# Attention values loaded once and spread on the chip, with two heads taken in one operation

### What does this kernel compute?

```python
B, H, S, D = 4, 8, 768, 64           # chunk, left, right, memory = 32, 16, 8, 8
for c in range(S // 32):
    q_c = q[:, :, 32 * c:32 * c + 32]
    band = slice(max(0, 32 * c - 16), min(S, 32 * c + 40))
    k_full = concatenate([mem_k, k[:, :, band]], axis=2)
    v_full = concatenate([mem_v, v[:, :, band]], axis=2)
    a = softmax(scale * (q_c @ k_full.T))
    out[:, :, 32 * c:32 * c + 32] = a @ v_full
x = out.reshape(3072, 512)
x = soft_moe(x, phi, w1, w2)          # 8 experts of 4 slots, 512 -> 1024 -> 512
y = (s * relu(x @ w_in) ** 2 + b) @ w_out
```

### Which lines change?

The values of a unit come as two arrays of 40 rows, one for each head: 32 rows with 25 blocks of 65 columns, and 8 memory rows of which 24 blocks are loaded. Four loads take the place of one. GpSimd then copies 24 rows, moved by one block, from partitions 0 (64) to partitions 32 (96); TensorE waits for these copies. The scores of a chunk are laid 80 columns apart in PSUM. VectorE takes the maximum of both heads in one operation and the subtraction in four that put the probabilities in the new order of rows; the normalisation takes both heads at once, and so does the exponential on ScalarE.

```diff
-                sp.dma_start(v_win[:, n % NV], v[n]).then_inc(v_loaded[n % NV], 16)
+                for a in range(2):
+                    sp.dma_start(v_win[a * WIN:a * WIN + CHUNK, n % NV], v[n, a, 0:CHUNK]).then_inc(v_loaded[n % NV], 16)
+                for a in range(2):
+                    sp.dma_start(v_win[(a + 1) * WIN - MEM:(a + 1) * WIN, n % NV, 0:NCH * VC], v[n, a, CHUNK:CHUNK + MEM, 0:NCH * VC]
+                                 ).then_inc(v_loaded[n % NV], 16)
...
             pool.wait_ge(ident_ready, 4 + NF + GROUPS)
+            for n in range(UNITS):
+                pool.wait_ge(v_loaded[n % NV], 64 * (n // NV) + 64)
+                for a in range(2):
+                    if n or a:
+                        pool.wait_ge(v_spread, 2 * n + a)
+                    nc.gpsimd.tensor_copy(v_win[a * WIN + CHUNK:a * WIN + CHUNK + NEXT, n % NV, 0:NCH * VC],
+                                          v_win[a * WIN:a * WIN + NEXT, n % NV, VC:(NCH + 1) * VC]
+                                          ).then_inc(v_spread, 1)
+
+            pool.wait_ge(v_spread, 2 * UNITS)
             nc.gpsimd.memset(slotT[:], 0.0).then_inc(slotT_cleared, 1)
...
-            def exps(n, a):
-                act.wait_ge(shifted, 2 * n + a + 1)
-                part = prob[:, :, a * WIN:(a + 1) * WIN]
-                nc.scalar.activation(part, part, ACT.Exp, scale=SCALE).then_inc(probs_ready, 1)
+            def exps(n):
+                act.wait_ge(shifted, 4 * n + 4)
+                nc.scalar.activation(prob[:], prob[:], ACT.Exp, scale=SCALE).then_inc(probs_ready, 2)
...
                 if n + 1 < UNITS:
-                    exps(n + 1, 0)
+                    exps(n + 1)
                 if n >= 1:
                     xT_copy(n - 1, 0)
                 if 1 <= n < UNITS:
                     xT_copy(n - 1, 1)
-                if n + 1 < UNITS:
-                    exps(n + 1, 1)
...
-            def softmax(n, a):
-
-                sv = bank[SB[a]][:, 0:NT * WIN].rearrange("p (t c) -> p t c", c=WIN)
+            def softmax(n):
+
+                steps = pair[SB[0] // 2][:, :, 0:2 * NT * STEP].rearrange("p a (t k c) -> p a t k c", k=2, c=STEP)
+                sv = pair[SB[0] // 2][:, :, 0:2 * NT * STEP].rearrange("p a (t c) -> p a t c", c=2 * STEP)[:, :, :, 0:WIN]
                 dve.wait_ge(scores_made, 2 * n + 2)
-                nc.vector.tensor_reduce(smax[:, a], sv, X, ALU.max).then_inc(max_ready, 1)
-                dve.wait_ge(max_ready, 2 * n + a + 1)
-                nc.vector.tensor_tensor(prob[:, :, a * WIN:(a + 1) * WIN], sv,
-                                        smax[:, a].unsqueeze(2).to_broadcast([P, NT, WIN]), ALU.subtract
-                                        ).then_inc(shifted, 1)
+                nc.vector.tensor_reduce(smax[:], sv, X, ALU.max).then_inc(max_ready, 1)
+                dve.wait_ge(max_ready, n + 1)
+                for a in range(2):
+                    lanes = prob[:, :, a * WIN:(a + 1) * WIN].rearrange("p t (k c) -> p t k c", k=2)
+                    low = smax[:, a].unsqueeze(2).unsqueeze(3)
+                    nc.vector.tensor_tensor(lanes[:, :, :, 0:NEXT], steps[:, a, :, :, 0:NEXT],
+                                            low.to_broadcast([P, NT, 2, NEXT]), ALU.subtract).then_inc(shifted, 1)
+                    nc.vector.tensor_tensor(lanes[:, :, :, NEXT:CHUNK],
+                                            steps[:, a, :, 0, NEXT:STEP].rearrange("p t (k c) -> p t k c", k=2),
+                                            low.to_broadcast([P, NT, 2, MEM]), ALU.subtract).then_inc(shifted, 1)
...
-                nc.vector.tensor_tensor(own(n)[:, :, a * D:(a + 1) * D], ov[:, :, 0:D],
-                                        orec[:, a].unsqueeze(2).to_broadcast([P, NT, D]), ALU.mult
-                                        ).then_inc(x_ready, 1)
+                nc.vector.tensor_scalar(osum[:], ov[:, :, :, D], EPS, None, ALU.add).then_inc(osum_ready, 1)
+                dve.wait_ge(osum_ready, 2 * n + 1)
+                nc.vector.reciprocal(orec[:], osum[:]).then_inc(osum_ready, 1)
+                dve.wait_ge(osum_ready, 2 * n + 2)
+                nc.vector.tensor_tensor(own(n).rearrange("p t (a c) -> p a t c", a=2), ov[:, :, :, 0:D],
+                                        orec[:].unsqueeze(3).to_broadcast([P, 2, NT, D]), ALU.mult
+                                        ).then_inc(x_ready, 2)
...
-                x_transposes(n - 1, 1, (v_loaded[0], 16 * m + 16))
+                x_transposes(n - 1, 1, (v_spread, 4 * m + 2))
...
-                x_transposes(n - 1, 0, (v_loaded[1], 16 * m + 16))
+                x_transposes(n - 1, 0, (v_spread, 4 * m + 4))
```

More of the change, by code:

```diff
@@ L22, in build @@
     BAND = LEFT + CHUNK + RIGHT
-    WIN = v.shape[1] // 2
-    MEM = WIN - BAND
-    NCH = v.shape[2] // (D + 1)
+    MEM = v.shape[2] - CHUNK
+    WIN = BAND + MEM
+    NCH = v.shape[3] // (D + 1) - 1
+    NEXT = WIN - CHUNK - MEM
     S = NCH * CHUNK
@@ L53, in build @@
     assert FK == HP and B == EXP // 2 and WIN == 64 and 2 * D == P and SLOTS * 4 == P and NF == 2 and NT == 6
-    assert GTOK == 2 * P and v.shape[2] == NCH * VC and QK == S + NCH * STEP + WIN - STEP
+    assert GTOK == 2 * P and NEXT == 24 and QK == S + NCH * STEP + WIN - STEP
     out_t = out.rearrange("(n t p) c -> n t p c", t=TT, p=P)
@@ L107, in build @@
     a[0] = max(a[0], region + 4 * SLOT // 2)
-    v_win = sb("v_win", [P, NV, NCH * VC], base=a)
+    v_win = sb("v_win", [P, NV, (NCH + 1) * VC], base=a)
     prob = sb("prob", [P, NT, P], base=a)
@@ L165, in build @@
     with ctx:
-        bank = [ctx.enter_context(nc.psum_tensor(f"bank{i}", [P, 512], F32)) for i in range(8)]
+        pair = [ctx.enter_context(nc.psum_tensor(f"pair{i}", [P, 2, 512], F32)) for i in range(4)]
+        bank = [pair[i // 2][:, i % 2] for i in range(8)]
         def sem(name):
@@ L173, in build @@
         qk_loaded = [sem(f"qk_loaded{i}") for i in range(NQ)]
-        v_loaded = [sem(f"v_loaded{i}") for i in range(NV)]
+        v_loaded, v_spread = [sem(f"v_loaded{i}") for i in range(NV)], sem("v_spread")
         scores_made, max_ready = sem("scores_made"), sem("max_ready")
@@ L351, in _ @@
             act.wait_ge(stats_set, 2)
-            exps(0, 0)
-            exps(0, 1)
+            exps(0)
             for n in range(UNITS + 1):
@@ L443, in normalise @@
-            def normalise(n, a):
-                ov = bank[OB[a]][:, 0:NT * VC].rearrange("p (t c) -> p t c", c=VC)
+                nc.vector.tensor_reduce(smax[:], sv, X, ALU.max).then_inc(max_ready, 1)
[8 more added lines that the diff above has]
+                                            low.to_broadcast([P, NT, 2, MEM]), ALU.subtract).then_inc(shifted, 1)
@@ L446, in normalise @@
+            def normalise(n):
+                ov = pair[OB[0] // 2][:, :, 0:NT * VC].rearrange("p a (t c) -> p a t c", c=VC)
                 dve.wait_ge(attn_made, 2 * n + 2)
-                if a == 0 and n >= 1:
+                if n >= 1:
                     dve.wait_ge(xt_made, 2 * n)
-                if a == 0 and n >= 2:
+                if n >= 2:
                     dve.wait_ge(x_kept, n - 1)
-                nc.vector.tensor_scalar(osum[:, a].unsqueeze(2), ov[:, :, D:VC], EPS, None, ALU.add
-                                        ).then_inc(osum_ready, 1)
@@ L453, in normalise @@
-                dve.wait_ge(osum_ready, 4 * n + 2 * a + 1)
-                nc.vector.reciprocal(orec[:, a], osum[:, a]).then_inc(osum_ready, 1)
-                dve.wait_ge(osum_ready, 4 * n + 2 * a + 2)
-                nc.vector.tensor_tensor(own(n)[:, :, a * D:(a + 1) * D], ov[:, :, 0:D],
-                                        orec[:, a].unsqueeze(2).to_broadcast([P, NT, D]), ALU.mult
-                                        ).then_inc(x_ready, 1)
+                nc.vector.tensor_scalar(osum[:], ov[:, :, :, D], EPS, None, ALU.add).then_inc(osum_ready, 1)
@@ L530, in _ @@
             nc.vector.memset(orec[:, 1], 0.0).then_inc(comb_lo, 2)
-            softmax(0, 0)
-            softmax(0, 1)
+            softmax(0)
             for n in range(UNITS + 1):
@@ L541, in _ @@
                 if n + 1 < UNITS:
-                    softmax(n + 1, 0)
-                    softmax(n + 1, 1)
+                    softmax(n + 1)
                 if u == 1 and b >= 0:
@@ L547, in _ @@
                 if n < UNITS:
-                    normalise(n, 0)
-                    normalise(n, 1)
+                    normalise(n)
                 if u == 2 and b >= 0:
@@ L708, in scores @@
                     for a in range(2):
-                        last = nc.tensor.matmul(bank[SB[a]][g * CHUNK:(g + 1) * CHUNK, t * WIN:(t + 1) * WIN],
+                        last = nc.tensor.matmul(bank[SB[a]][g * CHUNK:(g + 1) * CHUNK, t * 2 * STEP:t * 2 * STEP + WIN],
                                                 query(u, a, c * CHUNK, CHUNK), keys(u, a, c), start=True, stop=True)
@@ L1019, in _lay_out @@
```

(6 more changed lines are left out.)

### What does the profiler show before the change?

One profiled execution on the slowest core, in us unless ns is written; L12 is line 12 of the kernel. 1 busy time (PEld: TensorE's weight loads), 2 busy tenths in 40 slices (PEclk: granted clock), 3 DMA queues, 4 the chain that ended last, 5 costly groups with the idle time before them and its releaser, 6 DMA issues.

```text
span 476.4 us, 12214 instructions
## 1 busy us (share of the span) xinstructions
PE 432.9 (91%) x5151; PEld 324.0 (68%) x5151; DVE 261.7 (55%) x502; ACT 199.6 (42%) x365; POOL 2.8 (1%) x14
## 2 busy tenths in 40 slices
PE   2687788878999859999799999999999999999996
PEld 2555565656633327888588888888888888888885
DVE  2367777867521058886644464446444644464443
ACT  2256464646221137555334444444444444444441
POOL 2000000000000000000000000000000000000000
PEclk9899999999999887999999999999999999999999
DMA  7889999999889990000200020002000200020002
GB/s 290 310 335 418 419 417 418 419 420 429 354 329 422 422 410 6 2 1 1 89 0 1 0 89 0 0 0 88 0 0 0 88 0 0 0 87 2 0 1 88
DMA packets 13508, 75.71 MB, mean 159 GB/s; under 512 B 2224, under 2 KB 2224, under 8 KB 9392
## 3 DMA queue, kind: packets, MB, share of 16 engines
q1 hardware_dynamic: 13488, 75.44, 39.1%
HBM read 69.14 MB, written 6.29 MB: 158 GB/s over the span
## 4 chain that ended last, share of the span: by engine, by line
PE 79%; DMA 12%; DVE 4%; issue 3%; ACT 2%; SPq 0%; DVEq 0%; ACTq 0%
PE bank L961 19%; PE bank L962 19%; PE bank L963 19%; DMA v_win<-in_v 7%; PE bank L952 5%; DMA ring<-in_w_in 4%; PE bank L886 3%; PE bank L726 3%; PE bank L709 2%; PE bank L740 2%; PE bank L718 2%; PE bank L910 2%; PE bank L834 1%; DMA qkT<-in_qk 1%; PE bank L771 1%
## 5 line engine op out<-in xcount | busy, mean ns | idle before, releaser
L961 PE MATMUL bank<-wo_hi,g_hi 128*128 128x512 f32 x384 | 152.4, 397 | 3.3 <-DVE y_out L664 2.5
L962 PE MATMUL bank<-wo_lo,g_hi 128*128 128x512 f32 x384 | 151.8, 395 | 0.0
L963 PE MATMUL bank<-wo_hi,g_lo 128*128 128x512 f32 x384 | 150.7, 393 | 0.0
L648 DVE TENSOR_TENSOR sqr<-relu 128x512 f32<-128x512 f32 x96 | 66.4, 692 | 107.6 <-ACT relu L408 107.3
L408 ACT ACTIVATE relu<-bank 128x512 f32<-128x512 f32 x96 | 57.4, 598 | 159.2 <-PE bank L952 155.4
L961 PEld LDWEIGHTS bank<-wo_hi,g_hi 128*128 128x128 f32 x384 | 72.6, 189 | 21.5 <-DVE y_out L664 3.2
L963 PEld LDWEIGHTS bank<-wo_hi,g_lo 128*128 128x128 f32 x384 | 72.7, 189 | 16.7
L962 PEld LDWEIGHTS bank<-wo_lo,g_hi 128*128 128x128 f32 x384 | 72.7, 189 | 16.2
L652 DVE TENSOR_TENSOR g_lo<-sqr,g_hi 128x512 fp32r<-128x512 f32 x96 | 66.6, 693 | 4.1
L411 ACT ACTIVATE g_hi<-relu 128x512 fp32r<-128x512 f32 x96 | 61.0, 635 | 3.1
L952 PE MATMUL bank<-comb,wh 128*128 (+1 forms) x96 | 39.3, 412 | 2.7 <-DVE wh L631 2.5
(11 more groups left out here) (110 smaller groups left out, 300.3 us busy)
## 6 DMA issues: line engine op xcount, KB each, us to landing
ring<-in_w SPq DMA_DIRECT2D x16, 1024.0 KB, 10.9
qkT<-in_qk SPq DMA_DIRECT2D x16, 876.0 KB, 8.6
v_win<-in_v SPq DMA_DIRECT2D x16, 780.0 KB, 10.7
ring<-in_w SPq DMA_DIRECT2D x5, 2048.0 KB, 13.5
w_first<-in_w SPq DMA_DIRECT2D x3, 2048.0 KB, 13.3
out<-y_out SPq DMA_DIRECT2D x24, 256.0 KB, 2.1
ring<-in_w_out SPq DMA_DIRECT2D x4, 1024.0 KB, 19.9
ring<-in_w_in SPq DMA_DIRECT2D x4, 1024.0 KB, 14.8
```

Source lines behind the costliest of these rows:

```text
L648: nc.vector.tensor_tensor(sqr[:, f % 2], relu[:, f % 2], relu[:, f % 2], ALU.mult).then_inc(sqr_ready, 1)
L961: nc.tensor.matmul(bank[t][:], g_hi[:, f % 4, cols], wo_hi[:, f], start=(f == 0), stop=False)
L962: nc.tensor.matmul(bank[t][:], g_hi[:, f % 4, cols], wo_lo[:, f], start=False, stop=False)
L963: last = nc.tensor.matmul(bank[t][:], g_lo[:, f % 4, cols], wo_hi[:, f], start=False, stop=(f == KF - 1))
```

### How long did it take before?

| | |
|---|---|
| time, median of 3 runs | 478.07 us (477.84 to 479.7) |
| profiled execution: its own time, its span | 478.18 us, 476.4 us |
| TensorE busy | 432.9 us (91% of the span) |
| VectorE, ScalarE, GpSimd busy | 261.7, 199.6, 2.8 us |
| DMA moved | 75.71 MB |
| shares of the chain that ended last | PE 79%, DMA 12%, DVE 4%, issue 3%, ACT 2% |
| of these, the load of `v_win` | 7% |

### What did the forecast say?

The prediction took the attention, about 30 to 115 us, to be bound by its loads; a unit of 4.6 + 2.7 = 7.3 us, 0.75 more, loses about 10 us over 13 units, giving 488 us, between 468 and 503.

### Faster or slower?

Change in run time: +7.5%.

The changed kernel takes 514.12 us, median of four runs (512.82 to 516.07), against 478.88 us of the kernel before: a ratio of 1.0755 (95% interval 1.0723 to 1.0788). The profiled execution has a span of 512.1 us against 476.4 us, about 36 us more.

The account below looks back on a forecast made before the run.

Parts of the forecast that it names:

- Loads at a DMA share near 1.0: Attention, about 30 to 115 us: bound by its loads, DMA share 1.02 at 420 GB/s, with PE waiting for values.
- the four loads of a unit at 2.7 us: Loads of values in the attention: 2.7 us a unit, between 1.2 at undiminished rate and 7.8 in proportion to partitions.
- 4.6 + 2.7 = 7.3 us: Time of one attention unit: other loads 4.6 us plus values 2.7; 0.75 us more a unit, about 10 over 13 units.
- The rule on partitions: Loads of values: 32 partitions reach half of the ports, 189 GB/s, so the two larger loads take an estimated 2.2 us.
- The estimate of 1.45 us each: Two GpSimd copies between landing and use of the values: 1.45 us each, at 0.93 ns an element.
- the slack: Attention: the slack a shorter queue would give, eaten by the 3 us of GpSimd copies between landing and values.
- save some 0.8 us a unit off the path: Merged VectorE and ScalarE operations in the attention: they save some 0.8 us a unit, off the path.

### Why the prediction named the right side and too small a loss

The prediction was 488 us, between 468 and 503, and gave a slower kernel a chance of 0.53; the kernel took 514.12 us. The side was right at little more than even chances, and the loss came out at 36 us in place of 10.

The main cause of the 36 us is the shape of the new loads. Loads that fill 32 and 8 partitions in place of 128 made the DMA queue, which sets the pace of the attention, carry 267 GB/s in place of 420 while it stayed full. With the old operations, the old bytes and only the load split into four of 32 partitions, the kernel took 530.7 us (one run) against 477.75; with the new loads back on all 128 partitions, and all else of the change kept, it took 492.9; with the new loads and copies but the old order on ScalarE it still took 514.9 us.

- *What bounds the attention.* Loads at a DMA share near 1.0, as the prediction read it. This held: TensorE waits for values in both kernels, 8.0 us in all before and 20.9 us after, there for the copies behind the loads.
- *Fewer bytes do not help if the rate falls.* The prediction put the four loads of a unit at 2.7 us, between 1.2 us at full rate and 7.8 us in proportion to partitions, with no row for the place between. Their packets took 2.35 us of the sixteen engines. This term was well placed, in part by luck.
- *The step that failed* is the other one of the same sum, "4.6 + 2.7 = 7.3 us": the 4.6 us of the two wide loads were taken as unchanged. A unit took 9.2 us. The packets of these untouched loads became longer, from a mean of 272 to 439 ns for 7,008 bytes and from 314 to 412 ns for 8,192 bytes, 6.8 us in place of 4.7. So 13 units lost 35 us and not 10. Narrow loads are not only slow themselves, they slow the wide loads that share the queue with them. The packets of weights show when: in the changed kernel the 449 with no packet of values in flight beside them had a mean of 322 ns, the 170 with more than six of them in flight one of 670 ns; in the kernel before, whose loads of values were wide, both had 314 ns. By what mechanism is not shown.
- *The rule on partitions.* The Trainium skill (SBUF — State Buffer, "Door 1: The DMA port swizzle") says that partitions 0 to 31 reach 8 of the 16 ports, so half of the bandwidth. The packets agree: 462 ns at the median against 238 for the same 6,240 bytes when the old load was split into four of 32 partitions. The growth of the wide loads beside them is in the runs only.
- *The copies.* The estimate of 1.45 us each was right, 1.48 us by the trace. That they eat into the slack was wrong in effect: without them the kernel took 513.4 us against 514.1.
- *The merged operations.* The prediction let them "save some 0.8 us a unit off the path". By themselves they took 0.5 us a unit off the engines' busy time (VectorE 261.7 to 255.2 us, ScalarE 199.6 to 197.9 us in 16 units). That this helps was wrong in its direction, though it cost nothing here. With the one wide load put back they alone took 492.5 us, 14.8 us more than before: one exponential over both heads stands in ScalarE's order ahead of both xT copies, TensorE waits for those (19.6 us in 14 waits, 1.2 us in two waits before), and the period becomes that of a chain through three engines. With the exponential cut back into two, one ahead of the copies and one behind them, that kernel took 478.2 us. In the changed kernel the slower queue hides all of it: the same edit left it at 514.9 us.

How the kernel fares with the fewer bytes, wide loads and the old order on ScalarE together was not tried, nor were loads of 8 rows by themselves.

### What carries over to other kernels?

Where a full DMA queue sets the pace, count the partitions that a load fills before its bytes: a third fewer bytes of values in narrow loads cost 36 us, and most of it was paid by the wide loads in the same queue: of 2.5 us more of packets a unit, 2.1 us. Merging two operations into one saves their overhead but also takes away a place between them, where another engine's work was being released; look at who waits for what stood there. And a loss found by undoing one part may be hidden under another: only the run that undoes it inside the changed kernel says what it costs there.

### What did the runs show of the hardware?

While a GpSimd copy runs, some VectorE operations take longer. In the changed kernel the product L527 (128x768, both inputs in SBUF) took 958 to 2,061 ns, and an addition on 128x6 (L522) 172 to 1,071 ns; in the same kernel without the copies they took 957 to 960 and 172 to 174 ns. Here is one case, the timeline of the changed kernel:

```profile
100.28 3.03 POOL L311 COPY v_win<-v_win 24x1560 f32<-24x1560 f32 x2 [6.48 <-DMA v_win<-in_v]
...
100.95 0.84 DVE L522 TENSOR_SCALAR rowden<-rowsum 128x6 f32<-128x6 f32 x1
...
102.05 2.06 DVE L527 TENSOR_TENSOR comb<-comb_e,rowsum 128x768 f32<-128x768 f32 x1
```

The Trainium skill (SBUF — State Buffer, "Who interferes with whom") says that a VectorE instruction with two SBUF inputs contends with a GpSimd instruction that reads SBUF, and that of two that contend the later one waits for the whole of the other. L527 agrees to within 0.2 us: it took 1.10 us longer than without copies, where the second copy had 1.26 us to go.

Once these operations stood on the chain that ended last (start, us, what):

```profile
138.29 1.08 DVE rowden L522
...
139.62 2.06 DVE comb L527
```

There they took 2.0 us more than without copies. The time as a whole shows nothing of it: without the copies the kernel took 513.4 us (one run) against 514.12.
